# Attention scores with query rows on the partitions: exp from PSUM, probabilities transposed, values stationary

**Profile.** The page is one execution under the profiler, slowest core; times in us unless marked ns, Lnnn a source line. Parts: engine busy times, 40 slices in busy tenths (PEclk is TensorE's granted clock), DMA queues, the critical chain, the costliest instruction groups (busy, mean ns, idle before and its releaser), DMA issues.

```text
span 1050.0 us, 15539 instructions
## 1 busy us (share of the span) xinstructions
PE 984.1 (94%) x6384; PEld 903.9 (86%) x6384; DVE 428.2 (41%) x722; ACT 494.4 (47%) x717; POOL 413.8 (39%) x151
## 2 busy tenths in 40 slices
PE   5899999999999999999999988899999999999998
PEld 4798998998989989899899877688888888888897
DVE  4546445455554554645645442533121211312111
ACT  4567767676676767767767653322101110120110
POOL 2558668577676775865857660000000000000000
PEclk9789989998998999999999998899999999999999
DMA  7512112112121121211210111200100000010010
GB/s 170 170 47 56 36 46 69 24 46 69 23 67 48 24 69 46 47 45 47 69 23 2 23 38 44 81 0 1 41 1 1 33 8 1 1 41 1 1 41 21
DMA packets 90502, 42.42 MB, mean 40 GB/s; under 512 B 75840, under 2 KB 81984, under 8 KB 90432
## 3 DMA queue, kind: packets, MB, share of 16 engines
q1 hardware_dynamic: 90432, 41.43, 15.0%
HBM read 36.70 MB, written 4.72 MB: 39 GB/s over the span
## 4 chain that ended last, share of the span: by engine, by line
PE 83%; ACT 9%; DVE 3%; issue 3%; DMA 0%; POOL 0%; SPq 0%; DVEq 0%
PE o_ps L441 23%; PE s_ps L404 8%; PE s_ps L405 6%; PE s_ps L473 6%; PE s_ps L475 6%; PE s_ps L474 6%; ACT sT L580 4%; PE o_ps L494 4%; PE o_ps L495 4%; PE o_ps L496 4%; PE ring L422 3%; PE ring L494 3%; PE ring L496 3%; PE ring L495 3%; ACT sT L562 2%
## 5 line engine op out<-in xcount | busy, mean ns | idle before, releaser
L352 POOL TENSOR_TENSOR sT<-sT,m_bc 128x1536 f32<-128x1536 f32 (+2 forms) x96 | 363.4, 3814 | 199.8 <-ACT m_bc L570 199.8
L441 PE MATMUL o_ps<-v,sT 128*128 128x65 f32 (+1 forms) x2592 | 342.1, 281 | 33.3 <-ACT sT L580 33.3
L441 PEld LDWEIGHTS o_ps<-v,sT 128*128 128x128 f32 x2592 | 331.4, 202 | 40.6 <-ACT sT L580 40.5
L562 ACT ACTIVATE sT<-s_ps 128x512 f32<-128x512 f32 (+1 forms) x288 | 187.5, 651 | 190.8 <-PE s_ps L405 190.1
L697 DVE TENSOR_TENSOR M<-s_ps,M 128x512 f32<-128x512 f32 (+1 forms) x224 | 169.6, 757 | 172.8 <-ACT sT L562 171.6
L404 PE MATMUL s_ps<-q_hi,kT 128*128 128x256 f32 (+1 forms) x576 | 197.0, 355 | 4.3 <-DVE M L697 2.7
L405 PE MATMUL s_ps<-q_lo,kT 128*128 128x256 f32 (+1 forms) x576 | 170.2, 309 | 0.0
L580 ACT ACTIVATE sT<-sT 128x1536 f32<-128x1536 f32 (+1 forms) x96 | 157.2, 1640 | 0.7 <-POOL sT L352 0.3
L611 ACT ACTIVATE t_sb<-s_ps 128x1024 f32<-128x1024 f32 x36 | 36.9, 1026 | 256.1 <-PE s_ps L475 255.5
L758 DVE CAST g_hi<-t_sb 128x1024 fp32r<-128x1024 f32 x36 | 25.0, 694 | 262.5 <-PE ring L496 244.0
L473 PE MATMUL s_ps<-x_hi,w_in_hi 128*128 128x512 f32 (+1 forms) x320 | 118.9, 372 | 6.1 <-DVE w_in_lo L741 6.1
(11 more groups left out here) (55 smaller groups left out, 959.2 us busy)
## 6 DMA issues: line engine op xcount, KB each, us to landing
k_raw<-in_k_dram SPq DMA_DIRECT2D x32, 288.0 KB, 4.2
v<-in_v_dram SPq DMA_DIRECT2D x32, 288.0 KB, 4.2
q_raw<-in_q_dram SPq DMA_DIRECT2D x16, 512.0 KB, 4.9
w_in_raw<-in_moe_w_in_dram SPq DMA_DIRECT2D x8, 512.0 KB, 8.2
w_out_raw<-in_moe_w_out_dram SPq DMA_DIRECT2D x8, 512.0 KB, 5.1
out_dram<-o_sb SPq DMA_DIRECT2D x16, 256.0 KB, 2.4
q_tail<-in_q_dram SPq DMA_DIRECT2D x16, 64.0 KB, 4.5
out_dram<-o_sb SPq DMA_DIRECT2D x4, 128.0 KB, 2.3
```

Of the source, the lines that this page charges most:

```text
L352: pool.tensor_tensor(dst, dst, row, ALU.add).then_inc(sub_done, 1)
L441: last = pe.matmul(dst[:, c:c + n], src[:, t, i * PART:(i + 1) * PART], rhs, start=(t == 0 and i == 0), stop=(t == KB - 1), skip_group_che ...
L562: act.activation(s_block(u, t).rearrange("p (h c) -> p h c", h=2), s_slot(u, t)[:, :, 0:width(u)], ACT.Copy).then_inc(kept, 1)
```

**Old kernel.**

| | before |
|---|---|
| median of 3 runs | 1046.07 us (1043.98 to 1047.82) |
| profiled execution, its own time | 1051.8 us |
| span of the profile | 1050.0 us |
| TensorE busy, mean granted clock | 984.1 us (94%), 0.958 |
| ScalarE busy | 494.4 us (47%) |
| VectorE busy | 428.2 us (41%) |
| GpSimd busy | 413.8 us (39%) |
| TensorE's share of the chain that ended last | 83% |

**Task.**

```python
def _attn_ref(q, k, v):
    B, H, S, D = q.shape
    factor = 2
    scale = 1.0 / np.sqrt(D)
    q_pool = q.reshape(B, H, S // factor, factor, D).mean(axis=3)
    scores = scale * np.matmul(q_pool, k.transpose(0, 1, 3, 2))
    scores = scores - np.max(scores, axis=-1, keepdims=True)
    attn = np.exp(scores)
    attn = attn / (np.sum(attn, axis=-1, keepdims=True) + 1e-09)
    return np.matmul(attn, v).astype(np.float32)

def _moe_ref(x, w_in, w_out):
    h = x @ w_in
    sp = np.where(h > 20.0, h, np.log1p(np.exp(np.minimum(h, 20.0))))
    g = h * np.tanh(sp)
    return (g @ w_out).astype(np.float32)

# x = attention output as (2304, 512); result = _moe_ref(x, w_in, w_out)
```

**Change tried.** Scores now stand with queries on the partitions. A pair is nine tiles of 128 query rows (four of each head, and one that holds the 64 remaining rows of both), each with 1152 keys in three PSUM banks of 384 columns out of a ring of four. VectorE takes the row maximum straight from the banks, ScalarE takes exp straight from the banks with the negative maximum as bias and gives the row sum along with it, VectorE adds the partial sums and takes the reciprocal, and GpSimd multiplies the probabilities by it in SBUF. Three tiles later TensorE transposes the nine 128x128 blocks of probabilities in fp32, ScalarE and VectorE copy them to SBUF, and the value product, with a head's values (64 columns) as the stationary operand, gives the transposed output of the two heads in the two column halves, in four visits per unit. ScalarE copies that into xT.

```diff
+    TL = 4
+    TILES = [(0, 0), (0, 1), (1, 0), (1, 1), (0, 2), (0, 3), (1, 2), (1, 3), (None, TL)]
+    N_TILES = 9 * PAIRS
+    CW = 3 * PART
+    N_P = 5
+    LAG = 3
+    PV_AT = [1, 2, 3, 4]
+    VISITS = [(0, 2), (2, 4), (4, 6), (6, 9)]
+    K_AT = [0, 3, 5]
+    Q_AT = [1, 4, 6, 7]
+    TURNS = [(0, 4), (4, 8), (8, 9)]
+    STEPS = N_TILES + LAG + 4
...
+    def unit_end(u):
+        return 9 * (u // 2) + (3 if u % 2 == 0 else 8)
+    def unit_of(r):
+        return 2 * (r // 9) + (r % 9 > 3)
+    def pieces(r):
+        return [(0, 1), (1, 3)] if 3 * r % 4 == 3 else [(0, 2), (2, 3)]
+    def piece_of(k):
+        r, c = divmod(k, 3)
+        return 2 * r + (c >= pieces(r)[0][1])
+    def prep_of(step):
+        p = step // 9 + 1
+        if p >= PAIRS:
+            return None, 0
+        if step % 9 in K_AT:
+            return "keys", 3 * p + K_AT.index(step % 9)
+        if step % 9 in Q_AT:
+            return "queries", 4 * p + Q_AT.index(step % 9)
+        return None, 0
+    def visits(step):
+        for u in range(UNITS):
+            if step - LAG - unit_end(u) in PV_AT:
+                return [(u, PV_AT.index(step - LAG - unit_end(u)))]
+        return []
...
+        probs = [place(f"probs{i}", [PART, S]) for i in range(N_P)]
+        pT = [None] * 2
+        for i in range(2):
+            pT[i] = place(f"pT{i}", [PART, KB, 2 * width(i)])
+        row_sum = place("row_sum", [PART, 4, 3])
...
+        s_ps = ps("s_ps", [PART, 4, 512])
+        o_ps = ps("o_ps", [PART, 512])
+        ring = [ps(f"ring{i}", [PART, 512]) for i in range(3)]
+        y_ps = [o_ps, ring[0], ring[1], ring[2]]
...
+        def wait_kept(eng, r, j):
+            if j == 1:
+                eng.wait_ge(kept_dve, r + 1)
+            else:
+                eng.wait_ge(kept_act, 2 * r + (1 if j == 0 else 2))
+        def scores_of(r, j):
+            c0, c1 = pieces(r)[j]
+            b0 = (3 * r + c0) % 4
+            return s_ps[:, b0:b0 + c1 - c0, 0:CW]
+        def turned_to(r, j):
+            u, (h, n) = unit_of(r), TILES[r % 9]
+            t0, t1 = TURNS[j]
+            dst = pT[u % 2][:, t0:t1]
+            if h is None:
+                return dst.rearrange("p t (h c) -> p t h c", h=2)[:, :, :, 2 * PART:2 * PART + TAIL]
+            c0 = h * width(u) + n % 2 * PART
+            return dst[:, :, c0:c0 + PART]
+        def turned_from(r, j):
+            t0, t1 = TURNS[j]
+            src = ring[j][:, 0:(t1 - t0) * PART]
+            if TILES[r % 9][0] is None:
+                return src.rearrange("p (t h c) -> p t h c", t=t1 - t0, h=2)
+            return src.rearrange("p (t c) -> p t c", t=t1 - t0)
+        def wait_pT_free(eng, r):
+            u = unit_of(r)
+            if u >= 2:
+                eng.wait_ge(pv_done, len(VISITS) * (u - 1))
...
+            def normalize(r):
+                pool.wait_ge(recip_done, r + 1)
+                pool.tensor_scalar(probs[r % N_P][:], probs[r % N_P][:], recip[:, r % 4:r % 4 + 1], None,
+                                   ALU.mult).then_inc(p_ready, 1)
             sum_q(1)
...
+            for r in range(N_TILES):
+                if r % 9 == 8 and r // 9 + 2 < PAIRS:
+                    sum_q(r // 9 + 2)
+                normalize(r)
...
+            def scores(r):
+                p, (h, n) = r // 9, TILES[r % 9]
+                if r % 9 == 0:
+                    pe.wait_ge(k_lo_done, 3 * (p + 1))
+                    pe.wait_ge(q_lo_done, 4 * (p + 1))
+                for j, (c0, c1) in enumerate(pieces(r)):
+                    if 3 * r + c1 - 1 >= 4:
+                        pe.wait_ge(exp_done, piece_of(3 * r + c1 - 1 - 4) + 1)
+                    for c in range(c0, c1):
+                        dst, cols = s_ps[:, (3 * r + c) % 4, 0:CW], slice(c * CW, (c + 1) * CW)
+                        for q_part in (q_hi[p % 2], q_lo[p % 2]):
+                            first = q_part is q_hi[p % 2]
+                            for g in (0, 1) if h is None else (h,):
+                                c0 = Q_COL[g, n]
+                                last = pe.matmul(dst, q_part[:, c0:c0 + PART], kT[p % 2][:, g, cols],
+                                                 start=first and g == (h or 0), stop=not first and g == (1 if h is None else h))
+                    last.then_inc(s_full, 1)
+            def wait_third_bank(step):
+                kind, i = prep_of(step - 1) if step else ("queries", 3)
+                for before in range(step - 1, -1, -1):
+                    if kind or step > LAG + 1:
+                        break
+                    kind, i = prep_of(before) if before else ("queries", 3)
+                if kind:
+                    prep_read(pe, kind, i)
+                if 0 <= step - 1 - LAG < N_TILES:
+                    wait_kept(pe, step - 1 - LAG, 2)
+            def turn(r, j):
+                t0, t1 = TURNS[j]
+                if j == 0:
+                    pe.wait_ge(p_ready, r + 1)
+                if j < 2:
+                    if r == 0:
+                        prep_read(pe, "queries", 3)
                     else:
...
+                        wait_kept(pe, r - 1, j)
+                for t in range(t0, t1):
+                    last = pe.transpose(ring[j][:, (t - t0) * PART:(t - t0 + 1) * PART],
+                                        probs[r % N_P][:, t * PART:(t + 1) * PART], ident[:])
+                last.then_inc(turned, 1)
+            def values(u, j):
+                p, w = u // 2, width(u)
+                t0, t1 = VISITS[j]
+                for n in range(3):
+                    if TURNS[n][0] < t1 and t0 < TURNS[n][1]:
+                        wait_kept(pe, unit_end(u), n)
+                if j == 0:
                     pe.wait_ge(v_loaded[p % 2], 32 * (p // 2 + 1))
...
+                    wait(pe, x_done, u)
+                for t in range(t0, t1):
+                    for h in range(2):
+                        last = pe.matmul(o_ps[h * HALF:(h + 1) * HALF, 0:w], v_sb[p % 2][:, t, h, :],
+                                         pT[u % 2][:, t, h * w:(h + 1) * w], start=(t == 0), stop=(t == KB - 1))
                 last.then_inc(pv_done, 1)
...
+            for i in range(4):
+                turn_queries(i)
+            for step in range(STEPS):
+                if step < N_TILES:
+                    scores(step)
+                if 0 <= step - LAG < N_TILES:
+                    turn(step - LAG, 0)
+                    turn(step - LAG, 1)
+                for u, j in visits(step):
+                    values(u, j)
+                kind, i = prep_of(step)
+                if kind:
+                    wait_third_bank(step)
+                    (turn_keys if kind == "keys" else turn_queries)(i)
+                if 0 <= step - LAG < N_TILES:
+                    if not kind:
+                        wait_third_bank(step)
+                    turn(step - LAG, 2)
+                if step in HIDDEN_AT:
+                    hidden(HIDDEN_AT.index(step))
+            pe.wait_ge(x_done, UNITS)
             for i in range(N_UNITS):
-                if 0 < i < N_UNITS - 2:
+                if i + 2 < N_UNITS:
                     hidden(i + 2)
                 project(i)
...
+            def exps(r, j):
+                c0, c1 = pieces(r)[j]
                 if j == 0:
...
+                    act.wait_ge(bias_ready, r + 1)
+                    if r >= N_P:
+                        act.wait_ge(turned, 3 * (r - N_P + 1))
+                    if r >= 4:
+                        act.wait_ge(sum_done, r - 3)
+                act.activation(probs[r % N_P][:, c0 * CW:c1 * CW].rearrange("p (n c) -> p n c", c=CW),
+                               scores_of(r, j), ACT.Exp, bias=bias[:, r % 2:r % 2 + 1],
+                               accum_out=row_sum[:, r % 4, j:j + 1]).then_inc(exp_done, 1)
+            def keep_turned(r, j):
+                act.wait_ge(turned, 3 * r + j + 1)
+                if j == 0:
+                    wait_pT_free(act, r)
+                act.activation(turned_to(r, j), turned_from(r, j), ACT.Copy).then_inc(kept_act, 1)
             def keep_x(u):
-                act.wait_ge(xt_full, u + 1)
                 b, g = divmod(u // 2, HP)
...
+                act.wait_ge(pv_done, len(VISITS) * (u + 1))
+                c0 = b * MAIN + u % 2 * 2 * PART
+                last = act.activation(xT[:, g, c0:c0 + 2 * PART], o_ps[:, 0:2 * PART], ACT.Copy)
+                if u % 2 == 1:
+                    c0 = TAIL0 + b * TAIL
+                    last = act.activation(xT[:, g, c0:c0 + TAIL], o_ps[:, 2 * PART:width(u)], ACT.Copy)
+                last.then_inc(x_done, 1)
...
+            for step in range(STEPS):
+                if 0 <= step - 1 - LAG < N_TILES:
+                    keep_turned(step - 1 - LAG, 2)
+                kind, i = prep_of(step - 1) if step else (None, 0)
+                if kind:
+                    (keys_hi if kind == "keys" else queries_hi)(i)
+                if 0 <= step - LAG < N_TILES:
```

(186 more changed lines are left out.)

218 lines of the change are left out of this document (34 added, 184 removed).

**Predicted.** TensorE was taken to pace attention before at 4.22 us a tile; a cycle of maximum, exp and scores would take 3.85 us, saving 0.37 us a tile, 53 us over 144 tiles: 992 us, range 935 to 1050.

**Outcome.** Change in run time: -3.2%.

The changed kernel takes 1011.41 us (median, 1008.94 to 1015.51) against 1045.03 us for the kernel before beside it: ratio 0.9679, 95% interval 0.9639 to 0.9719, 33.6 us faster. The prediction said 992 us, 935 to 1050.

What follows compares the result with a forecast made beforehand.

Steps and rivals of the forecast that it cites:

- 4.22 us a tile: Attention stage of the kernel before: TensorE sets the pace, 19.0 us a unit, a unit being 4.5 new row tiles.
- TensorE's sum: TensorE per tile after: scores 1.2 us, nine transposes 1.0, four value matmuls 1.0, preparation 0.2, in all 3.4 us.
- The ring: Attention stage: next tile waits for maximum (1.5 us), first exp (0.9) and its own scores (1.2), 3.6 us in all.
- handovers: Between engines in the attention stage: they bring the 3.6 us wait cycle of a tile to about 3.85 us.
- at worst: GpSimd in the attention stage: its 1152 columns a tile take at most 2.6 us.
- the drain: Claimed to stay about as long as in the kernel before; no size in us given.
- The other side: Attention stage: VectorE's in-order work makes a tile 4.6 us, TensorE's clock falls in gaps, about 1100 us; slower 0.15.

**Why the prediction was right in its time and wrong in its reasons.**

The forecast was a stage 53 us shorter because a row tile would take 3.85 us in place of 4.22, with the hand-over to the feed-forward part as long as before: 992 us. Measured were 1011.4 us, 33.6 us less than before. The time fell within the range and on the right side, in part by luck: the stage gave 22.8 us in place of 53, and 13.5 us came from outside it, where nothing was forecast.

**The main cause.** TensorE's own work in the attention stage did not change. The stage less TensorE's waits is 557.1 - 28.6 = 528.5 us in the kernel before with its exp issued one key block earlier (and two of three key blocks of the subtraction ahead of it left out), and 560.5 - 33.7 = 526.8 us in the changed kernel with its query sums cut short; in both the granted clock was 1.00. What the change took away is most of the loss behind one wait per pair. In the kernel before, TensorE waited 1.7 us once per pair for an exp that stood right before the value matmuls in ScalarE's order, and behind 12 of these 15 waits it ran the next microseconds at 1.2 GHz. The lower clock cost 35.9 us of the 598.5 us stage, about 28 of them behind this wait and 7 at the start of the stage. The changed kernel lost 11.5 us of 575.7, about 5 of them at the start. That difference of 24.4 us is the 22.8 us by which the stage became shorter, since its waits (39.6 against 40.6 us) and TensorE's work are equal within the rounding of the clock, up to 3 us in each loss. The proof by experiment: moving that exp, in the kernel before with the shortened subtraction, brought its stage to 557.1 us and its time to 1012.1 us, level with the changed kernel, while the shortened subtraction alone left it at 1045.3 us with the wait in place; and the changed kernel without its query-sum burst has a stage of 560.5 us. Without their one disturbance the two orders of the attention cost the same. The Trainium skill, TensorE: Matmul & The Clock Gate, section HAM oscillation, describes DMA waits between short bursts of matmuls that put the clock back to half for the next burst. The trace agrees in the effect, with a granted clock of 0.50 from 332 to 336 us, but the wait ahead of it was one of 1.69 us for an exp.

**The step that failed: the kernel before as the measure.** The prediction took 4.22 us a tile of the kernel before as what TensorE needed, and set a sum of 3.4 us of work after against it. Of the 598.5 us stage, 4.16 us a tile, 0.25 us were the lower clock and 0.28 us were waits, and only 3.6 us were work. The clock stood in the prediction only as a danger for the new kernel.

**TensorE's sum.** 3.4 us a tile were forecast; 526.8 us over 144 tiles are 3.66. Value matmuls at 0.25 us for 256 and 0.31 us for 320 columns fit the 0.25 us that were read from the transposes' time per column; transposes took 0.12 us instead of 0.11. The terms were sound, each a little short. They replaced work of about the same size. As an estimate from these rows, 16.8 us a pair of 65-column value matmuls went, with the turning and spreading of maxima, and some 10 us of new value matmuls and 10 us of transposes came.

**The ring.** The forecast had the next tile's scores wait for maximum and exp of the last, at 3.85 us with handovers. The measured 4.0 us look like it, but the ring is not what set them: with most of VectorE's low parts left out, which a ring through VectorE would have turned into some 41 us, the time fell by 8 us only, and with half of GpSimd's scaling left out as well it stayed at 988.7 us, 3.81 us a tile, of which TensorE's 3.66 are the floor.

**GpSimd.** The forecast's 2.6 us a tile "at worst" came from the time per column of the subtraction, 2.26 ns; the scaling took 2.78 ns per column, 3.2 us a tile, and the query sums of 3.3 us per pair were not counted at all. Those sums are what hurt: cut to 4 of 64 columns they give back 13 us, with the scaling whole.

**The hand-over.** The forecast that "the drain stays about as long" was wrong: 17.6 us became 9.0. In the old order ScalarE copied the last unit's spread maxima and then idled 4.56 us for the turned output of the unit before, ahead of its split of x; in the new one the split starts 3.6 us behind the last score matmul. This is read from the two timelines and not tested by a run. With 1.5 us ahead of the stage and 3.4 us behind it this is over a third of the gain.

**The other side.** The forecast of 1100 us from in-order queues did not come. VectorE's order does hold TensorE up (13.0 us of waits for key low parts), but those waits are short and the clock mostly stays up.

**What to carry to other kernels.**

Before a busy engine's stage is taken as its work, split it in three: the waits, the time lost at the lower clock, and the rest; here 33 us of waits for exp, 2.1 us a pair, stood beside 36 us lost to the lower clock, about 28 of them right behind the longer wait. Then look whether one instruction moved in another engine's order removes the wait: issuing one exp a block earlier bought as much as this rewrite, in a kernel that leaves out two of three key blocks of the subtraction ahead of that exp; it shows what the order is worth and is no replacement. In a kernel with a tight lag between engines, a rare burst (3.3 us of sums in every ninth tile) can cost what a slow steady operation does not.

**What the runs showed of the hardware.**

An fp32 value matmul with a 128x64 stationary operand stands in the trace as two records; 576 calls gave 1152, at 0.126 us each for 256 columns and 0.153 us for 320, at full clock. The Trainium skill, TensorE: Matmul & The Clock Gate, Part 3, tells of matmuls in different column groups that run concurrently. No sign of it here: 0.153 us a record is no less than the 0.15 us that a 320-column score matmul took in the kernel before (376.44 to 376.59 us), and visits of two key blocks took the same with neighbours in the same half (1.24 against 1.22 us).

Exp with the row sum costs a second ScalarE instruction, the read of the accumulator, 0.197 us each and two a tile. A scaling by a value per partition on GpSimd took 3.20 us for 128x1152, more per column than the two-operand addition of 128x1536 in 3.47 us.

The clock did not fall behind every wait: it stayed at 1.00 with 28 waits of up to 1.0 us in the kernel before with its exp issued earlier, and with 14 of 0.8 to 0.95 us in the changed kernel without its query-sum burst. In the changed kernel it fell behind 4 of 14 waits of 0.5 to 0.9 us for a scaled tile, among them the one of 0.80 us with another of 0.88 us 2.2 us later, and in the kernel before behind 12 of 15 waits of 1.4 to 1.7 us.
